# The token list in two picks, and the dense network's first up products between the last slot's steps

**Profiler page.** One profiled execution on the slowest core, in us unless ns is written; L12 is line 12 of the kernel. 1 busy time (PEld: TensorE's weight loads), 2 busy tenths in 40 slices (PEclk: granted clock), 3 DMA queues, 4 the chain that ended last, 5 costly groups with the idle time before them and its releaser, 6 DMA issues.

```text
span 1374.9 us, 20536 instructions
## 1 busy us (share of the span) xinstructions
PE 1326.4 (96%) x6726; PEld 1092.7 (79%) x6727; DVE 545.3 (40%) x995; ACT 301.1 (22%) x623; POOL 418.5 (30%) x337
## 2 busy tenths in 40 slices
PE   7984999999999999979999999999999999999998
PEld 5663888888888888858888888888888888888887
DVE  6886221222212222144444444433444344444344
ACT  5781222222222122231111111211212112121111
POOL 3332764775873517675020020200201002001010
PEclk9996999999999999989999999999999999999999
DMA  7991778544553324441010010100100101001000
GB/s 260 356 329 51 248 236 271 161 108 138 178 181 107 114 92 145 153 160 47 1 62 0 1 61 0 60 1 0 61 0 31 31 0 61 0 0 46 1 31 16
DMA packets 62222, 130.52 MB, mean 95 GB/s; under 512 B 10896, under 2 KB 21200, under 8 KB 62192
## 3 DMA queue, kind: packets, MB, share of 16 engines
q1 hardware_dynamic: 38480, 72.33, 15.5%
q0 software_dynamic: 12000, 36.55, 8.6%
q10 hardware_dynamic: 11712, 21.24, 5.1%
HBM read 91.24 MB, written 38.85 MB: 95 GB/s over the span
## 4 chain that ended last, share of the span: by engine, by line
PE 91%; DVE 3%; SPq 2%; DMA 2%; issue 1%; ACT 1%; DVEq 0%; ACTq 0%
PE PS L854 27%; PE PS L864 27%; PE PS L731 15%; PE PS L762 15%; PE PS L755 2%; DMA work<-in_x_reads 1%; PE PS L719 1%; PE PS L835 1%; SPq L337 1%; PE PS L607 0%; PE PS L619 0%; DVE work L1292 0%; PE PS L565 0%; SPq L312 0%; DVE work L1153 0%
## 5 line engine op out<-in xcount | busy, mean ns | idle before, releaser
L864 PE MATMUL PS<-weights,operands 128*128 128x512 f32 x1632 | 395.8, 390 | 0.9 <-DVE work L1363 0.7
L854 PE MATMUL PS<-operands,weights 128*128 128x512 f32 (+1 forms) x1728 | 395.1, 379 | 0.0
L854 PEld LDWEIGHTS PS<-operands,weights 128*128 128x128 f32 x1728 | 314.7, 189 | 61.5
L864 PEld LDWEIGHTS PS<-weights,operands 128*128 128x128 f32 x1632 | 304.1, 188 | 63.4 <-DVE work L1363 1.1
L531 POOL DMA_INDIRECT out<-work,sorted_words x32 | 31.4, 982 | 625.3 <-ACT work L1064 618.0
L1361 DVE TENSOR_SCALAR work<-PS 128x512 f32<-128x512 f32 (+1 forms) x144 | 95.3, 662 | 309.1 <-PE PS L854 309.1
L1058 ACT ACTIVATE operands<-work 128x512 fp32r<-128x512 f32 (+1 forms) x144 | 87.7, 609 | 589.2 <-DVE work L1363 589.2
L731 PE MATMUL PS<-weights,operands 128*128 x888 | 212.3, 395 | 1.1 <-DVE operands L1323 1.1
L762 PE MATMUL PS<-weights,operands 128*128 x888 | 212.1, 394 | 0.8 <-DVE operands L1334 0.8
L731 PEld LDWEIGHTS PS<-weights,operands 128*128 128x128 f32 x888 | 164.0, 188 | 34.8 <-issue 1.3
L762 PEld LDWEIGHTS PS<-weights,operands 128*128 128x128 f32 x888 | 164.0, 188 | 34.4 <-issue 1.1
(11 more groups left out here) (174 smaller groups left out, 793.8 us busy)
## 6 DMA issues: line engine op xcount, KB each, us to landing
raw_weights<-in_w SPq DMA_DIRECT2D x24, 512.0 KB, 3.5
work<-in_w SPq DMA_DIRECT2D x24, 512.0 KB, 3.5
y_slots<-work ACTq DMA_DIRECT2D x41, 256.0 KB, 2.3
x_slots<-work SPq DMA_DIRECT2D x39, 256.0 KB, 4.0
work<-x_slots ACTq DMA_DIRECT2D x39, 256.0 KB, 2.7
work<-in_x_scores SPq DMA_DIRECT2D x16, 576.0 KB, 6.9
raw_weights<-in_w POOLq DMA_DIRECT2D x16, 512.0 KB, 7.1
work<-in_x_reads SPq DMA_DIRECT2D x16, 512.0 KB, 7.5
```

The source lines that it names most:

```text
L854: mm = pe.matmul(PS[:, up_bank(s, f), 0:n], W[:, c0:c0 + P], y[k][:, 0:n], start=(k == 0 and y is yTh and w == W1H), stop=(k == KD - 1 and ...
L864: return pe.matmul(PS[:, 4 + t, :], g[f % 2][:, t * P:(t + 1) * P], W[:, c0:c0 + DM], start=(f == 0 and g is gh and w == W2H), stop=(f == ...
```

**Timings so far.**

- time, median of 3 runs: 1381.34 us (1379.12 to 1382.38)
- the profiled execution's own time: 1376.61 us
- its span: 1374.9 us
- TensorE matmul busy: 1326.4 us (96%)
- VectorE busy: 545.3 us (40%)
- ScalarE busy: 301.1 us (22%)
- GpSimd busy: 418.5 us (30%)
- mean granted TensorE clock: 0.986

**Task.**

```python
def _moe_ref(x, expert_emb, tau, w1, w2):
    ...
    logits = xn @ en.T / tau
    expert_idx = np.argmax(logits, axis=1)
    ...
    for e in range(E):
        mask = expert_idx == e
        h = np.maximum(x[mask] @ w1[e], 0.0)
        out[mask] = gate_w[mask, None] * (h @ w2[e])

def _moe2_ref(x, w_in, w_out):
    h = x @ w_in
    g = h * np.clip(h + 3.0, 0.0, 6.0) / 6.0
    return g @ w_out

def reference(...):
    attn_out = _attn_ref(x, state)      # B, H, S, D = 8, 8, 512, 64, 32 state rows
    x = transpose(attn_out).reshape(4608, 512)
    x = _moe_ref(x, ...)                # E, D, F = 8, 512, 1024
    return _moe2_ref(x, ...)            # 512 -> 2048 -> 512
```

**Modification.** The routing builds the slot masks and picks in two parts, slots 0 to 7 and 8 to 40; gathers from slot 8 on wait for the second list. The one-hot array is written in its own order. The gate and sorting steps of VectorE come behind slot 0's split of x, and VectorE does half of slot 0's relu. There are 16 spare products behind the first pick in place of 18, and 4 in place of 16 ahead of slot 1's products. At the end of the expert loop slot 39's hidden rows are turned ahead of the dense network's operands; slot 40's hidden rows are turned behind the first up group, and its second products stand in the middle of the second; twelve spare products are new. Supertile 0 has a buffer of its own (y_part) for its fourth operand, and its first PSUM banks change. Some tiles are laid out anew in shared memory.

```diff
+SOON = 8
+LATER = SLOT_TILES - SOON
...
+        y_part = sb("y_part", [P, 2 * S], F32R)
+        first_yTh, first_yTl = yTh[0:3] + [y_part[:, 0:S]], yTl[0:3] + [y_part[:, S:2 * S]]
+        first_bank = (6, 7, 0, 6)
...
             def gather_x(j):
                 first = 0 if j % 4 >= 2 else 1
+                if j == SOON:
+                    pool.wait_ge(tokens_listed, 2)
...
-            pe.wait_ge(scaled_made, 1)
-            for i in range(TILES):
-                if i % (TILES // 2) == 0:
-                    pe.wait_ge(b_made, 2 * i // TILES + 1)
-                mm = pe.matmul(PS[:, 4, 0:2 * SLOT_TILES], r_B[:, i], r_A[:, i].rearrange("p a c -> p (a c)"),
-                               start=(i == 0), stop=(i == TILES - 1))
-            mm.then_inc(picked, 1)
+            def pick(part):
+                slots = slots_of[part]
+                pe.wait_ge(scaled_made, part + 1)
+                pe.wait_ge(numbered, part + 1)
+                for i in range(TILES):
+                    if i % (TILES // 2) == 0:
+                        pe.wait_ge(b_made, 2 * i // TILES + 1)
+                    mm = pe.matmul(PS[:, 4, 2 * slots.start:2 * slots.stop], r_B[:, i],
+                                   r_A[part][:, i].rearrange("p a c -> p (a c)"), start=(i == 0), stop=(i == TILES - 1))
+                mm.then_inc(picked, 1)
+
+            pick(0)
...
-            spare(18)
+            spare(10)
+            pick(1)
+            spare(6)
             pe.wait_ge(tables_made, 2)
             turn_x(0, 0)
             spare(8)
             first_products(0)
             turn_x(1, 1)
             turn_hidden(0)
-            spare(16)
+            spare(4)
             first_products(1)
...
             turn_x(LAST, 0)
             second_products(LAST - 2)
+            turn_hidden(LAST - 1)
             for k in range(KD - 1):
                 turn_first(k)
-            pe.wait_ge(ytl_made, 2)
-            turn_hidden(LAST - 1)
+            spare(6, 1)
+            second_products(LAST - 1)
             first_products(LAST)
             turn_first(KD - 1)
-            second_products(SLOT_TILES - 2)
-            turn_hidden(SLOT_TILES - 1)
-            second_products(SLOT_TILES - 1)
+            spare(6, 3)
...
             def mlp_up(s, f, n):
...
+                    if isinstance(s, int) and s == 0 and f == 1 and k == KD // 2:
+                        second_products(LAST)
...
             def supertile(s, tiles, next_tiles):
                 n = tiles * P
                 mlp_up(s, 0, n)
+                if isinstance(s, int) and s == 0:
+                    turn_hidden(LAST)
...
         # ScalarE
+            relu(LAST - 1)
+            split_x(LAST)
+            split_first(0)
+            split_hidden(LAST - 1)
+            split_first(1)
+            split_first(2)
+            store_y(LAST - 2, 0)
+            split_first(3)
+            relu(LAST)
+            store_y(LAST - 1, 1)
+            split_hidden(LAST)
...
         # VectorE
-            dve.tensor_tensor(r_oh_bf, r_first, r_small[:, 5].unsqueeze(2).to_broadcast((P, TILES, E)), ALU.is_equal)\
+            dve.tensor_tensor(r_oh, r_first.rearrange("p t e -> p e t"),
+                              r_small[:, 5].unsqueeze(1).to_broadcast((P, E, TILES)), ALU.is_equal)\
...
+            slot_equals(0)
+            slot_numbers(0)
+            for q in range(QUADS):
+                dve.wait_ge(x_stored[q], 16 * B)
             shape = (P, TILES // 2, P)
             for i in range(2):
                 half = slice(i * TILES // 2, (i + 1) * TILES // 2)
                 dve.tensor_tensor(r_B[:, half], ...).then_inc(b_made, 1)
...
+            slot_equals(1)
+            list_tokens(0)
+            slot_numbers(1)
             # the slot tables (tables_made), then
+            dve.tensor_copy(r_nt[:, 6], PS[:, 2, E:2 * E])
+            list_tokens(1)
...
             split_x(0)
+            gates()
+            dve.wait_ge(pe_m1, 2)
+            dve.tensor_scalar(hid[:, 512:1024], PS[:, 2, :], 0.0, None, ALU.max).then_inc(relu_done, 1)
...
+            split_x(LAST)
+            copy_y(LAST - 2, 0)
+            split_first(0)
+            split_hidden(LAST - 1)
+            for k in range(1, KD):
+                split_first(k)
+            copy_y(LAST - 1, 1)
+            split_hidden(LAST)
...
+            activate(0, 0, S)
+            copy_y(LAST, 0)
```

More of the change, by code:

```diff
@@ L59 @@
 SCALE = 1.0 / float(np.sqrt(D))
-WORK = 10146
+WORK = 9726
 LAST = SLOT_TILES - 1
+SOON = 8
+LATER = SLOT_TILES - SOON
 def wait_count(eng, sem, value):
@@ L91, in program @@
         before_bf = sb("before_bf", [P, P], BF16)
-        upto_bf = sb("upto_bf", [P, P], BF16)
-        same_expert = sb("same_expert", [P, E, TILES], BF16)
+        mask_words = sb("mask_words", [P, E * TILES // 2])
+        same_expert = mask_words[:].bitcast(BF16).rearrange("p (e t) -> p e t", e=E)
         logits = sb("logits", [P, TILES, E])
@@ L146, in program @@
         r = Area()
[L147 to L153, removed]
+        r_xT = r(2 * KD, P)
+        r_sq = r(DM)
+        r_A = [r(TILES, 2, SOON, dt=BF16)]
+        r_eq = [r(TILES, SOON, dt=BF16)]
         r_d = r(TILES, E)
@@ L156, in program @@
         r_first = r(TILES, E)
+        r.at = 6 * DM
+        r_eq.append(r(TILES, LATER, dt=BF16))
+        r.at = 8 * DM
+        r_tmp8 = r(SLOT_TILES, E)
+        r_te = r(SLOT_TILES)
         r_rank = r(TILES, E)
+        r_A.append(r(TILES, 2, LATER, dt=BF16))
+        r_small = r(8, TILES)
+        upto_bf = r(P, dt=BF16)
         r_oh = r(E, TILES, dt=BF16)
@@ L160, in program @@
         r_upto = r(E, TILES, dt=BF16)
-        r_small = r(8, TILES)
-        r_nt = r(6, E)
+        r_nt = r(7, E)
         r_nti = r(2, E, dt=I32)
@@ L168, in program @@
         assert r.at <= results_at, (r.at, results_at)
+        r.at = results_at
+        r_B = r(TILES, P, dt=BF16)
+        slots_of = (slice(0, SOON), slice(SOON, SLOT_TILES))
         r_x = ops[:, 4096:5120].bitcast(F32).rearrange("p (t c) -> p t c", t=2)
@@ L177, in program @@
         one = sb("one", [P, 1])
-        emb_bd = sb("emb_bd", [P, KD, HQ * E])
+        emb_bd = mask_words[:, 0:KD * HQ * E].rearrange("p (k c) -> p k c", k=KD)
         sq_scratch = sb("sq_scratch", [P, QC], BF16)
@@ L249, in program @@
         route_steps, tables_made, tokens_listed = sem("route_steps"), sem("tables_made"), sem("tokens_listed")
+        numbered = sem("numbered")
         b_made, picked = sem("b_made"), sem("picked")
@@ L692, in _ @@
             ranks = PS[:, 3, 0:E * TILES]
-            pe.matmul(ranks, upto_bf[:], r_oh.rearrange("p e t -> p (e t)"), start=True, stop=False)
+            pe.matmul(ranks, upto_bf, r_oh.rearrange("p e t -> p (e t)"), start=True, stop=False)
             pe.wait_ge(upto_made, 1)
@@ L697, in _, with unused @@
             pe.matmul(PS[:, 2, E:2 * E], ones_bf[:], r_upto[:, :, XTILES - 1], start=True, stop=True).then_inc(ranks_made, 1)
-            pe.wait_ge(scaled_made, 1)
-            for i in range(TILES):
-                if i % (TILES // 2) == 0:
-                    pe.wait_ge(b_made, 2 * i // TILES + 1)
-                mm = pe.matmul(PS[:, 4, 0:2 * SLOT_TILES], r_B[:, i], r_A[:, i].rearrange("p a c -> p (a c)"),
-                               start=(i == 0), stop=(i == TILES - 1))
-            mm.then_inc(picked, 1)
-            def unused():
-                return pe.matmul(PS[0:E, 7, 0:E], ones_bf[:, 0:E], ones_bf[:, 0:E], start=True, stop=True)
+            def pick(part):
[9 more added lines that the diff above has]
+            pick(0)
+            def unused(bank):
+                return pe.matmul(PS[0:E, bank, 0:E], ones_bf[:, 0:E], ones_bf[:, 0:E], start=True, stop=True)
             def turn_x(j, par):
@@ L736, in first_products, with operands_ready @@
                          for n in range(2)]
-                pe.wait_ge(xth_made, j + 1)
-                pe.wait_ge(xtl_made, j + 1)
-                wait_count(pe, relu_done, 2 * j)
+                def operands_ready():
+                    pe.wait_ge(xth_made, j + 1)
+                    pe.wait_ge(xtl_made, j + 1)
+                    wait_count(pe, relu_done, 2 * j)
+                within = isinstance(j, int) and j == 0
+                if not within:
+                    operands_ready()
                 with pe.If(need < E * CHUNKS):
+                    if within:
+                        operands_ready()
                     for i, term in enumerate(terms):
@@ L746, in first_products @@
                 with pe.Else():
-                    unused().then_inc(pe_m1, 1)
+                    if within:
+                        operands_ready()
+                    unused(1).then_inc(pe_m1, 1)
             def turn_hidden(j):
                 for n in range(2):
-                    pe.wait_ge(relu_done, 2 * j + n + 1)
+                    pe.wait_ge(relu_done, 2 if isinstance(j, int) and j == 0 else 2 * j + n + 1)
```

(109 more changed lines are left out.)

**Forecast.** In both places a chain over several engines sets the end while TensorE waits. Token listing with slots 0 and 1 3.9 plus handover 5.8 gives 9.7 us off 1381.34: predicted 1371.7 us, range 1368 to 1376.5.

**After the run.** The edit saved 0.65% of the run time.

The changed kernel takes 1370.29 us (median of 6 runs, 1366.59 to 1372.75) against 1378.77 us before in the same comparison; the ratio is 0.9935, 95% interval 0.9918 to 0.9952. That is 8.5 us less. A second comparison on another occasion gave 0.9951 (0.9930 to 0.9973), 6.8 us less.

What follows compares the result with a forecast made beforehand.

Steps and rivals of the forecast that it cites:

- The handover: Last slots to dense network: hidden turn of slot 39 at 599.4, loop from about 616.3; 5.8 us counted.
- whether the clock would be up: At the handover: loop 6.5 us earlier with the clock up, about 4.5 with it still down.
- The token list: Token listing with slots 0 and 1: shorter chain before the first products and between both slots, together 3.9 us.
- the sum to slot 0's first products: Token listing: earlier gather and faster one-hot step, less later slot tables and second pick; 2.7 us in all.
- between slot 0's and slot 1's products: Gap from 139.7 to 143.0: halved relu and 12 fewer spare products return about 1.2 us.
- The front of the sum: VectorE's token listing: first gather issues 2.5 us earlier; one-hot step may fall from 1.32 towards 0.6.
- The clock rival: Slots 0 and 1: low clock doubles each 5.7 us group (11.4 more), handover gives nothing; about 1383; slower 0.02.

**Why the prediction was right in size, and where one of its two terms was wrong.**

**The outcome.** The kernel went from 1378.77 to 1370.29 us (a second comparison: 6.8 us less), against a forecast of 9.7 us off (1371.7 us, range 1368 to 1376.5). The main cause is the new order at the handover from the expert loop to the dense network. With that order alone (the token list as before) the kernel took 1372.53 us, 6.1 us less; with the split token list alone it took 1377.26 us, 1.3 to 1.8 less. The order came with a buffer of its own for one operand in every run, and no run tried the two apart.

**The handover: the step was right, its size partly by luck.** The forecast had the dense network's steady loop, which opens with the third up group, start 5.8 us earlier: 6.5 with the clock up, about 4.5 with it down. Four traces of the old handover put the third up group 24.8 to 26.7 us behind the last slot's x turn (mean 25.9), four of the new one 19.0 to 20.4 (mean 19.8): 6.1 us. The forecast had built on one trace, with 24.8 us, and reckoned 18.2 for the new order with the clock up; the new order took 1.6 us more than that and the old one 1.1 more, and the two nearly cancel. In the first pair of traces alone the gain is 5.1 us.

The parts, in that pair: the first up group starts 8.8 us behind the x turn in place of 13.6, because slot 39's hidden rows are turned at 1.5 us in place of 5.4 and slot 40's hidden turn and its tiny matmul no longer stand ahead of the group. They and the activation's chain now run beside up products. Without the twelve spare products the group still starts at 8.7 us, and with eighteen added to the old order it still starts at 14.3 to 14.6: the start doesn't come from the spares. The forecast had it at 7.4, too early. One delay that it doesn't name stands between the tiny matmuls of slot 39's second and slot 40's first products: 0.9 to 1.0 us in each trace of the new order in which TensorE waited for nothing that the profile shows.

**The clock: a smaller share, and it needs the spares.** The old handover ran the first up group at half clock (granted clock 0.53, 1.2 GHz being half of 2.4): its twelve products took 4.9 us in place of 2.7. The forecast left open whether the clock would be up; it was, with the spare products. Without them the granted clock fell to 0.50 behind the gaps between the empty slots' steps, nine products took 4.19 us in place of 2.33, and the handover took 21.4 us in place of 19.8: about 1.6 of the 6.1 us are the spares', about 4.5 the order's. This split rests on one trace without spares, and the times don't resolve it (1371.20 us without them, 1370.29 and 1372.49 with them). In the old order the eighteen spares made the handover 23.6 us once and 27.1 once.

**A part given back.** Behind the third up group the kernels with the new handover need 752.8 to 752.9 us to the end, those with the old 752.1 to 752.5. Supertile 0's pair of up and down products takes 5.48 us there (614.82 to 620.30) in place of 5.44 (622.84 to 628.28), in the steps that read the new own buffer. It was seen in every trace with the new handover and not tried by itself. So the handover is worth about 5.5 us net.

**The token list: mis-sized, 3.9 forecast, about 1.7 measured.** The step that failed is the sum to slot 0's first products: 2.7 us were forecast, 1.3 came (means of the seven traces with the split list as changed and the three with one list). Of the 1.2 us forecast between slot 0's and slot 1's products 0.4 came. The front of the sum was right: the one-hot step fell from 1.32 to 0.64 us, and the first gather started 3.3 us earlier, counted from the one-hot step (2.5 plus the one-hot step were forecast). Then TensorE turned the gather's rows 5.6 to 6.2 us after the gather's start, 3.7 to 3.8 before, a delay for which the forecast has no term. The change puts a 1.32 us VectorE operation on the second pick's masks right beside GpSimd's first gather: the gather's instruction grew from 1.25 to 1.88 us, and its rows landed after 5.5 us in place of 3.6. With that operation moved away the instruction took 1.25 us again and the rows landed after 3.5, and the next gather, which then had the operation beside it, took 1.70 and landed after 6.0. The move doesn't bring the turn forward, as the second pick then ends later; it takes away TensorE's wait for the rows.

The Trainium skill, page "SBUF — State Buffer", section "Who interferes with whom", states that VectorE and GpSimd share a pair of ports, that a VectorE instruction with two inputs in SBUF contends with a GpSimd instruction that reads SBUF, and that in a probe a tensor_tensor on VectorE did not stall a DMA. The moved operation is such a tensor_tensor, and the gather reads its list from SBUF. The longer instruction (1.88 against 1.25 us) points the way of the first rule. The rows' late landing (5.5 against 3.5 us) goes against the probe, and the measurement decides. The delay of 2.0 us is also more than the operation's own 1.32, and no trace shows what the rest waited for.

**The clock rival: half true.** The forecast's way to the other side was a clock left low into slots 0 and 1, 11.4 us more, with nothing from the handover: about 1383 us. That time doesn't follow from its terms: 11.4 more and the token list's 3.9 less make 1388.8, and 1383 counts the handover's 5.8 as won. The low clock came, for the start of slot 0's group only. In six of seven traces with the split list TensorE waited 1.9 to 2.5 us for the rows, and the group took 6.0 to 6.6 us in place of 5.7; in the seventh it waited 1.2 us and the group took 5.8. With one list the group took 6.0 us in the one trace with a wait of 1.9, 5.7 in the other two. Slot 1's group was always at 5.7 to 5.8. That made the gap from slot 0's to slot 1's products 8.4 to 9.0 us in the six traces (9.0 to 9.4 with one list), 8.1 in the seventh. Seven traces put the stretch from the one-hot step to slot 0's second products at 36.3 us on average, three with one list at 38.1: 1.7 us.

**The sum.** 5.5 + 1.7 = 7.2 us, inside both measured intervals (6.6 to 11.3 and 3.7 to 9.7). The forecast time of 1371.7 us came near by one good term, one twice too large, and luck with the start: it was taken off 1381.34 us, the median of three runs, where six gave 1378.77. Not in the sum is the expert loop, 1.4 us shorter in the first trace. One unchanged program ran it at 12.29 us a slot in one execution and at 12.25 in another; yet the three traces with one list all had 12.29 and seven of eight with the split list 12.25, so part of that 1.4 us may belong to the change. It stays open.

**What to carry to other kernels.**

At a handover between two stages, look at the chain of small steps in front of the first dense work and let dense groups stand between them: here the start of the first group moved by 5 us with no work removed. When a list or an address is made earlier so that a gather starts earlier, look at what the vector engine does during that gather; 3.3 us won on the list became 1.4 at the turn. And a stretch that a trace shows shorter, outside the change, is worth a second trace of the same program before it is explained, and so is the stretch that a forecast starts from.

**What the runs showed of the hardware that was not expected.**

- A VectorE operation of 1.32 us beside a GpSimd gather made the gather's instruction 1.88 us in place of 1.25 and its rows 2.0 us later (landed after 5.5 in place of 3.5 us).
- Of two subtractions that overlap on VectorE and GpSimd, the one that started later was the slow one: VectorE's took 2.46 us when it started 0.08 us behind GpSimd's 2.00, and 0.69 when it started 0.06 us ahead, with GpSimd's then at 2.48. TensorE waited 2.46 us in place of 0.69 in the first case.
- Writing the one-hot array in its own order and reading the input with a stride took 0.64 us, writing it with a stride 1.32.
- The expert loop ran at 12.29 or 12.25 us a slot in different executions of one program, steady within each and with the granted clock at 1.00 in both; a group of 24 products took 5.49 us in one and 5.46 in the other.
